# Gated attention and two expert layers: the base inverse of the second chunk pair computed by GpSimd instead of VectorE

## What was changed

The 31 steps of the second pair (`cp` = 1) are issued by GpSimd, whole rows at once (62 instructions, with a product buffer of their own, `pool_prod`), once `ag` is scaled and `x` has its diagonal. VectorE's `base(1, ...)` calls are gone, and `columns_of(1)` waits for GpSimd's last step. The other pairs stay with VectorE, with their semaphore counts moved by one pair.

```diff
+        pool_prod = sba("pool_prod", [P, Q * Q // 4])
...
+        def base_turn(cp):
+
+            return cp - (cp > 1)
...
-            early = {1: FIRST_BASE, 2: Q - 1}.get(n, 28)
+            early = Q - 1 if n == 2 else 28
...
+            def second_pair_base():
+
+                for k in range(Q - 1):
+                    j, n = k + 1, Q - 1 - k
+                    part = pool_prod[:, 0:j * n].rearrange("p (j i) -> p j i", j=j)
+                    if k == 0:
+                        pool.wait_ge(s_ag, 2)
+                        pool.wait_ge(s_x0, 2)
+                    else:
+                        pool.wait_ge(s_pool_base, 2 * k)
+                    nc.gpsimd.tensor_tensor(part, x[:, 0:j, k].unsqueeze(2).to_broadcast([P, j, n]),
+                                            bc(ag[:, k, j:Q], j), ALU.mult).then_inc(s_pool_base, 1)
+                    pool.wait_ge(s_pool_base, 2 * k + 1)
+                    nc.gpsimd.tensor_tensor(x[:, 0:j, j:Q], x[:, 0:j, j:Q], part, ALU.subtract).then_inc(s_pool_base, 1)
...
             for t in range(-1, T):
...
                     nc.gpsimd.memset(x[:], 0.0).then_inc(s_xz, 1)
+                if t == -1:
+                    second_pair_base()
...
             def base(cp, lo, hi):
...
-                    now = STEPS * cp + base_ops(k)
+                    now = STEPS * base_turn(cp) + base_ops(k)
...
             def columns_of(cp):
-                dve.wait_ge(s_base, STEPS * (cp + 1))
+                if cp == 1:
+                    dve.wait_ge(s_pool_base, 2 * (Q - 1))
+                else:
+                    dve.wait_ge(s_base, STEPS * (base_turn(cp) + 1))
...
             norms(1)
-            base(1, 0, 5)
             u_half(0)
-            base(1, 5, 7)
             state_out(0)
             y_half(0)
             scaled_v(1)
-            base(1, 7, 9)
             r_out(1)
             pT_out(1)
             u_half(1)
             norm_columns(1)
-            base(1, 9, 10)
             state_out(1)
             weights_low(1)
             y_half(1)
-            base(1, 10, FIRST_BASE)
             x_low(0)
...
-                    if 1 <= cp < CP:
+                    if 2 <= cp < CP:
                         base(cp, base_done(cp, t, i - 1) if i else base_done(cp, t - 1, SLOT - 1), base_done(cp, t, i))
-                        if i == place(t, "low") - 1:
-                            columns_of(cp)
+                    if cp < CP and i == place(t, "low") - 1:
+                        columns_of(cp)
```

More of the change, by code:

```diff
@@ L215, in build @@
         s_base = sem("base_steps")
+        s_pool_base = sem("second_pair_base_steps")
         s_invt = sem("transposed_inverses_in_columns")
@@ L390, in build @@
         START = {0: 7, 1: 1}
-        FIRST_BASE = 12
         def place(t, name):
```

## The program it belongs to

```python
def _attn_ref(q, k, v, beta):          # q, k, v: (4, 8, 768, 48); beta: (4, 8, 768)
    k_n = k / (np.linalg.norm(k, axis=-1, keepdims=True) + 1e-06)
    state, y = np.zeros((B, H, D, D)), np.zeros_like(q)
    for t in range(S):
        kt, vt, bt = (k_n[:, :, t], v[:, :, t], beta[:, :, t, None])
        y[:, :, t] = np.einsum('bhd,bhde->bhe', q[:, :, t], state)
        v_old = np.einsum('bhde,bhd->bhe', state, kt)
        state = state + bt[:, :, :, None] * np.einsum('bhd,bhe->bhde', kt, vt - v_old)
    return y

def _moe_ref(x, w1, w2, w3, w_out):    # 3072 tokens, 384 -> 768 -> 384
    return np.maximum(np.maximum(x @ w1, x @ w2), x @ w3) @ w_out

def _moe2_ref(x, w_gate, w_noise, noise, w1, w2):   # 8 experts, 384 -> 1024 -> 384, top 2 by token
    ...
```

## The kernel as it stood

| | before |
|---|---|
| runs | 1064.56, 1065.53, 1066.09 us |
| profiled execution | 1066.34 us, span 1064.6 us, mean granted TensorE clock 0.964 |
| TensorE (PE) busy | 1001.9 us, 94% |
| VectorE (DVE) busy | 748.9 us, 70% |
| ScalarE (ACT) busy | 475.4 us, 45% |
| GpSimd (POOL) busy | 165.6 us, 16% |
| inverse multiplies on VectorE, all pairs | x366, 76.0 us, mean 250 ns |
| inverse subtracts on VectorE, all pairs | x366, 76.1 us, mean 250 ns |

### One profiled run, no edit

The page is one execution under the profiler, slowest core; times in us unless marked ns, Lnnn a source line. Parts: engine busy times, 40 slices in busy tenths (PEclk is TensorE's granted clock), DMA queues, the critical chain, the costliest instruction groups (busy, mean ns, idle before and its releaser), DMA issues.

```text
span 1064.6 us, 25662 instructions
## 1 busy us (share of the span) xinstructions
PE 1001.9 (94%) x10317; PEld 930.5 (87%) x10317; DVE 748.9 (70%) x1812; ACT 475.4 (45%) x707; POOL 165.6 (16%) x164
## 2 busy tenths in 40 slices
PE   4777989999999999999999999999999999999995
PEld 4675878789889888889899999999999999999994
DVE  6989497389489488542548876767767786776774
ACT  4511423523532622422245554556465564654563
POOL 0000000021012012022305321122121112112111
PEclk7579899899999999999999999999999999999998
DMA  9160031042042033024575544335162425536221
GB/s 324 45 152 1 4 104 36 22 131 52 22 122 63 3 88 76 3 70 155 179 244 179 121 120 120 86 50 171 23 179 45 148 53 154 166 52 169 39 38 23
DMA packets 71459, 102.03 MB, mean 96 GB/s; under 512 B 28624, under 2 KB 59856, under 8 KB 70992
## 3 DMA queue, kind: packets, MB, share of 16 engines
q1 hardware_dynamic: 59296, 78.51, 24.4%
q0 software_dynamic: 10992, 20.70, 10.2%
q10 hardware_dynamic: 1088, 1.65, 0.5%
HBM read 140.53 MB, written 29.51 MB: 160 GB/s over the span
## 4 chain that ended last, share of the span: by engine, by line
PE 83%; DVE 7%; ACT 3%; issue 2%; SPq 2%; DMA 1%; DVEq 0%; POOLq 0%; ACTq 0%
PE ps L1595 39%; PE ps L1741 21%; PE ps L1636 7%; PE ps L1478 3%; PE ps L1572 2%; PE ps L1562 2%; PE ps L1552 2%; PE ps L1461 2%; PE ps L1652 1%; PE ps L1513 1%; PE ps L1523 1%; DVE prod L977 1%; DVE x L981 1%; DVE joint L1015 1%; PE ps L1534 1%
## 5 line engine op out<-in xcount | busy, mean ns | idle before, releaser
L1595 PE MATMUL ps<-xr,wr_in 128*128 128x512 f32 x972 | 240.0, 400 | 3.4 <-DVE xr L1045 1.9
L1741 PE MATMUL ps<-w2r,hbT 128*128 128x384 f32 x1320 | 237.0, 337 | 0.8 <-DVE hbT L1265 0.3
L1741 PEld LDWEIGHTS ps<-w2r,hbT 128*128 128x128 f32 x1320 | 227.9, 188 | 2.5 <-DVE hbT L1265 2.5
L1595 PEld LDWEIGHTS ps<-xr,wr_in 128*128 128x128 f32 x972 | 180.9, 190 | 44.3 <-DVE xr L1045 2.3
L1595 PE MATMUL ps<-xbT,w1r 128*128 128x256 f32 x1728 | 211.0, 283 | 0.0
L1595 PEld LDWEIGHTS ps<-xbT,w1r 128*128 128x128 f32 x1728 | 210.1, 192 | 0.0
L639 POOL DMA_INDIRECT out_rows<-yb,idx x55 | 91.1, 1656 | 380.0 <-DVE yb L1277 291.3
L1091 DVE TENSOR_TENSOR w1r<-w1s,w1r 128x768 fp32r<-128x768 f32 x128 | 121.2, 957 | 19.3 <-ACT w1r L776 17.1
L792 ACT ACTIVATE hbT<-ps 128x512 fp32r<-128x512 f32 x96 | 57.3, 597 | 170.5 <-PE ps L1595 169.0
L776 ACT CAST w1r<-w1s 128x768 fp32r<-128x768 f32 x128 | 104.4, 828 | 24.9 <-DMA w1s<-in_we 24.9
L1091 DVE TENSOR_TENSOR w2r<-w2s,w2r 128x768 fp32r<-128x768 f32 x128 | 113.8, 951 | 1.4 <-ACT w2r L780 1.4
(11 more groups left out here) (209 smaller groups left out, 1019.3 us busy)
## 6 DMA issues: line engine op xcount, KB each, us to landing
w1s<-in_we SPq DMA_DIRECT2D x32, 1536.0 KB
w2s<-in_we SPq DMA_DIRECT2D x32, 1536.0 KB
xb<-rows SPq DMA_DIRECT2D x25, 402.0 KB
kv_s<-in_kv SPq DMA_DIRECT2D x24, 384.0 KB, 3.3
k_s<-in_k SPq DMA_DIRECT2D x12, 512.0 KB, 3.6
joint<-in_q SPq DMA_DIRECT2D x24, 256.0 KB
out_rows<-padrow SPq DMA_DIRECT2D x13, 384.0 KB, 4.4
w_in<-in_w_blocks SPq DMA_DIRECT2D x3, 1152.0 KB, 10.6
```

The lines of the kernel that those rows point to most:

```text
L1595: mm = pe.matmul(dst, w, m, start=(n == 0), stop=(n == len(todo) - 1))
L1741: mm = pe.matmul(ps[:, 6 + h, 0:MD], hbT[:, a, f, h * P:h * P + P], w2r[par][:, b, f], start=(f == 0 and n == 0), stop=(f == FT2 - 1 and n ...
```

## Forecast, written ahead of the run

TensorE, 94% busy, sets the end but waits on late VectorE in the first product pass; 1.47 + 4.42 us idle, 1.85 and about 1.4 us clock, less some 1 us, make 8 us: 1058.0 us, range 1054.5 to 1067.0.

## Timing with the edit

The edit saved 0.83% of the run time.

The changed kernel takes 1057.18 us (median of four runs, 1055.56 to 1057.6) against 1065.05 us (four runs, 1064.29 to 1066.09): a ratio of 0.9917, 95% interval 0.9898 to 0.9935, or 7.9 us faster. Its profiled execution took 1057.48 us, with a span of 1055.7 us. VectorE's busy time fell from 748.9 to 731.3 us, GpSimd's rose from 165.6 to 202.0 us, and the mean granted TensorE clock went from 0.964 to 0.971.

The account below looks back on a forecast made before the run.

Parts of the forecast that it names:

- TensorE's two waits of 1.47 and 4.42 us go, and about 1 us stays: First product pass: idle for VectorE's late maximum (1.47 us) and transpose of the second pair's inverse (4.42 us) goes, some 1 us stays.
- The clock comes back behind them: 1.85 us on the next nine matmuls, 1.4 us on the 128 small ones: Behind the waits TensorE's clock is low; recovering it gains 1.85 us on nine products and about 1.4 us on small ones.
- GpSimd needs 37 to 47 us and ends between 91 and 101 us: GpSimd's chain of 62 dependent instructions, startable at 53.72 us, takes 37 us, or about 47 us if two inputs cost twice.
- The change takes about 25 us from VectorE: The inverse's 61 multiplies and 61 subtracts, about 25 us by the page, leave VectorE's work between 53.7 and 105.05 us.
- Nothing is won before 82 us, as VectorE had pauses there: Taking the inverse's steps off VectorE before 82 us gains nothing, since VectorE had pauses there.
- TensorE is 99% busy behind the inverse, so most of the gain reaches the end: After the second pair's inverse TensorE is 99% busy, so most of the 8 us should reach the kernel's end.
- the sum of 8 us: Whole gain: 1.47 + 4.42 us idle, 1.85 and about 1.4 us of clock, less some 1 us of remaining wait.
- The break-even is a chain of 51.3 us: From 53.72 us to the old inverse's end at 105.05 us, GpSimd's chain breaks even at 51.3 us, 828 ns an instruction.
- the earliest transpose at 99.6 us: VectorE's transpose of the inverse cannot start much before 99.6 us, because its maximum of the eighth product stands ahead.

Follow-up runs that it names:

- second traces of both kernels: Repeat runs with no edit: the kernel before took 1064.54 us; the changed kernel, run again on one chip with the late-chain kernel, took 1056.96 us.
- both pairs on GpSimd: Against the changed kernel, all 31 steps of the third pair also go to GpSimd, besides the second pair: 1052.41 us, and 1052.47 us when run again.

## Afterwards

### Why the prediction was right

The forecast was 1058.0 us, and the kernel takes 1057.18 us, 7.9 us less than before. The main cause is that VectorE's queue no longer holds up TensorE in the first product pass, and that GpSimd finishes the inverse in time: TensorE's two waits of 1.47 and 4.42 us shrank to one of 0.67 us, and the low clock behind them (3.3 us) went with them. With 122 idle instructions of the old shapes put back on VectorE, and the inverse still made by GpSimd, both waits came back (3.00 and 2.91 us) and the kernel took 1071.31 us, collisions of the two engines included. With the inverse left out altogether it took 1057.43 us.

The steps of the forecast, in turn:

- **TensorE's two waits of 1.47 and 4.42 us go, and about 1 us stays.** So it came: the first is gone, and 0.67 us of the second stays. That rest is VectorE's own transpose, which stands behind the maximum of the eighth product; with no inverse at all it was 0.66 us.
- **The clock comes back behind them: 1.85 us on the next nine matmuls, 1.4 us on the 128 small ones.** It gave 4.21 - 2.33 = 1.88 us and 3.62 - 2.21 = 1.41 us. With GpSimd's chain held back by 8 us, a wait of 7.73 us stood there and both fell back (3.55 and 3.62 us); that kernel took 1066.18 us.
- **GpSimd needs 37 to 47 us and ends between 91 and 101 us.** It needed 41.5 us and ended at 96.5 us. The bounds came from a one-element copy of 427 ns and a memset of 0.93 ns an element. The multiply itself takes 0.24 us for 31 elements and 0.64 us for 256, so 0.40 us / 225 = 1.8 ns an element and under 0.2 us fixed: less fixed cost than the copy, twice the memset's price an element. Summed over the chain's sizes, these prices and the subtract's give an estimate of 32.0 us, and the gaps of 0.08 us between dependent instructions 4.8 us more. The last 4.7 us are collisions with VectorE, for which the 37 to 47 us had no term. So the range held, but in part by luck: too high a fixed cost offset too low a price an element and the missing collisions. The Trainium skill (GPSIMD Engine Reference, section 3.1) has about 2.6 cycles an element at 1.2 GHz for a two-input tensor_tensor, 2.2 ns. By that rule the chain's 10,912 elements would take an estimated 24 us besides the fixed part; the trace has somewhat less, 1.8 ns for the multiply and 1.96 ns for the subtract (0.25 to 0.69 us over 224 elements).
- **The change takes about 25 us from VectorE.** It takes less: its busy time fell by 17.6 us. The 25 us add up instruction times that overlap by up to 0.1 us; in the trace these 122 instructions cover 21.3 us. Collisions give 2.1 us back, since two groups of splits took 2.73 and 2.36 us instead of 1.49 us each; the remaining 1.6 us were not traced. The sum did not use this figure.
- **Nothing is won before 82 us, as VectorE had pauses there.** With only the first 12 steps given to GpSimd the kernel took 1063.61 us, and up to the end of the waits its timeline was that of the kernel before: the first product and the small matmuls were 24.84 us apart in both.
- **TensorE is 99% busy behind the inverse, so most of the gain reaches the end.** Most does, but the 99% hold only from 108 to 125 us and again from 200 to 600 us in the kernel before; from 125 to 200 us TensorE is busy 91% of the time, and there a part is lost. I take times from the start of the first product, in the second traces of both kernels. The second nine products behind the inverse come at 34.73 us before and at 25.86 us after: 8.9 us won. The fourth transposes of `y` come at 249.53 and 242.11 us: 7.4 us are left. The 1.5 us are given back behind the wait of 2.07 us for `hT` late in tile 0, where the state step and the outputs take 2.77 + 2.41 us in the changed kernel and 1.64 + 2.07 us before, at a lower granted clock. Why the clock falls behind this wait in one kernel and not in the other was not tried. Then the expert stage adds 0.7 us: 378.6 us from its first half block (18 matmuls of `w1r` and `xbT`) to its last, instead of 379.3 us. That is not the inverse's doing, since the kernel with only 12 steps moved has it as well. So the close match of 7.9 us with the sum of 8 us is in part luck: 8.9 us won in the pass, 1.5 us lost behind it, 0.7 us from a stage that the forecast had no term for.
- **The break-even is a chain of 51.3 us.** It holds: started 8 us later, the chain and its delay took 50.8 us (54.08 to 104.9 us), and the kernel was as slow as before, at 1066.18 us, ratio 1.0008 with an interval from 0.9999 to 1.0017.

What the forecast did not see is how thin the margin of the full gain is: how early VectorE can transpose varies from run to run with TensorE's clock. It set the earliest transpose at 99.6 us. In the second trace of the changed kernel VectorE was there at 96.93 us, 0.7 us behind the end of the chain. With the chain started 3 us later the kernel took 1059.6 us against 1056.96 us beside it, with a wait of 2.70 us on TensorE.

### What to carry to other kernels

Ask of an idle engine not whether it is faster, but whether its chain ends before the work that is wanted next: GpSimd needs 41.5 us for what takes 21 us of VectorE's time, and it still pays, because VectorE's queue was what TensorE waited for. Cut the work where the busy engine's own gaps are: dividing the third pair's inverse so that VectorE's nine steps fall into an idle stretch took the kernel to 1050.58 us, against 1053.46 us with VectorE's steps placed in front of something urgent. And take the margin from more than one trace, since the end of the chain and the moment at which it is wanted may hang on different engines.

### What the runs showed of the hardware

**VectorE and GpSimd hold each other up when VectorE reads two inputs in SBUF and GpSimd reads SBUF.** With the inverse left out, each group of three splits `wr_in<-w_in,wr_in` (two inputs in SBUF) takes 1.48 or 1.49 us. In the changed kernel, from VectorE's timeline:

```profile
80.86 2.73 DVE L1079 TENSOR_TENSOR wr_in<-w_in,wr_in 128x384 fp32r<-128x384 f32 x3
...
91.11 2.36 DVE L1079 TENSOR_TENSOR wr_in<-w_in,wr_in 128x384 fp32r<-128x384 f32 x3
```

and three GpSimd instructions under the first of them take 0.82, 0.90 and 0.81 us, where those of the same sizes on the way up took 0.60 to 0.69 us. At 74.63 us it was GpSimd alone that paid: 2.22 us for a subtract whose neighbour of 255 elements takes 0.69 us, while three such splits ran from 74.78 us at their full speed. The Trainium skill (SBUF — State Buffer, section "Who interferes with whom") says that a VectorE instruction with two SBUF inputs contends with a GpSimd instruction that reads SBUF. By that rule, the trace agrees. The same section says that issue order decides which of the two blocks; by the profile's start times, which are rough for GpSimd, the subtract had started 0.15 us before the splits and was the one held up, so the measurement differs. The splits were not on TensorE's path, which is why the collisions cost nothing in the changed kernel. With VectorE's old load put back beside GpSimd's chain they did: its transpose slipped from 105.05 us to 112.44 us, 3.9 us of it before the product pass, which started at 86.08 instead of 82.18 us.

**The low clock moves about between runs of one kernel.** The twelve transposes of `y` in the prologue take 2.79 us in some traces and 1.50 us in others, of the kernel before and of the later ones alike. In the changed kernel's first trace the granted clock was 0.66 of 2.4 GHz on average from 81 to 86 us, so part of that stretch ran at 1.2 GHz, and the 81 matmuls took 20.32 us against 18.65 us in its second trace. Nor does every low stretch follow a long wait: in one trace with both pairs on GpSimd the small matmuls kept their 2.21 us behind a wait of 0.76 us, and the nine matmuls after them took 3.83 us instead of 2.33 us, at a granted clock of 0.58 on average from 102 to 106 us.

**0.6 to 1.0 us lie in the expert stage of every kernel with the new code.** All but the first of its six steps take 63.0 to 63.1 us instead of 63.17 to 63.19 us. In it VectorE starts a split of `hbT` 0.10 us after ScalarE's cast ends, instead of 0.24 us. The code there is the same; why the wait is shorter was not tried and stays open.
